# Sixteen weight preparations moved beside the attention, and the rounding of weight sums moved to ScalarE, in a fused attention and two-MLP kernel

**Profile.** The page is one execution under the profiler, slowest core; times in us unless marked ns, Lnnn a source line. Parts: engine busy times, 40 slices in busy tenths (PEclk is TensorE's granted clock), DMA queues, the critical chain, the costliest instruction groups (busy, mean ns, idle before and its releaser), DMA issues. The chain is left out here.

```text
span 896.7 us, 16369 instructions
## 1 busy us (share of the span) xinstructions
PE 858.1 (96%) x6249; PEld 779.1 (87%) x6249; DVE 570.0 (64%) x902; ACT 439.0 (49%) x1069; POOL 287.7 (32%) x295
## 2 busy tenths in 40 slices
PE   8999999999999898978899999999999999999998
PEld 6899998999988887877788878888888888889986
DVE  6744556455454744576547587779767579676763
ACT  6653444344434333334334575657646367464643
POOL 6788014242242669898985000000000000000000
PEclk9999999999999999999999999999999999999999
DMA  9981177459544152323651766444365344454401
GB/s 317 331 194 58 59 225 172 121 162 208 145 132 130 48 163 83 107 83 106 198 191 53 237 198 218 117 117 118 118 192 184 117 118 119 153 150 122 116 1 71
DMA packets 94270, 128.97 MB, mean 144 GB/s; under 512 B 6000, under 2 KB 55024, under 8 KB 94192
## 3 DMA queue, kind: packets, MB, share of 16 engines
q1 hardware_dynamic: 91456, 118.74, 42.3%
q0 software_dynamic: 2736, 9.18, 5.6%
HBM read 102.86 MB, written 25.03 MB: 143 GB/s over the span
## 5 line engine op out<-in xcount | busy, mean ns | idle before, releaser
L1123 ACT ACTIVATE hid<-ps 128x384 f32<-128x384 f32 (+1 forms) x160 | 70.6, 441 | 193.8 <-PE ps L957 193.8
L957 PE MATMUL ps<-x7h,wr 128*128 128x384 f32 x672 | 145.5, 338 | 4.0 <-DVE hid L1528 2.4
L957 PEld LDWEIGHTS ps<-x7h,wr 128*128 128x128 f32 x672 | 121.1, 188 | 21.4 <-DVE hid L1528 3.8
L1528 DVE TENSOR_TENSOR hid<-ps,hid 128x384 f32<-128x384 f32 (+1 forms) x120 | 60.2, 502 | 101.9 <-PE ps L957 101.8
L986 PE MATMUL ps<-w_hi,g2l 128*128 128x512 f32 x288 | 114.1, 396 | 0.0
L986 PE MATMUL ps<-w_lo,g2h 128*128 128x512 f32 x288 | 113.7, 395 | 0.0
L986 PE MATMUL ps<-w_hi,g2h 128*128 128x512 f32 x288 | 112.0, 389 | 0.0
L1073 ACT ACTIVATE ps<-ps,stats 128x64 f32<-128x64 f32 (+1 forms) x196 | 56.5, 354 | 84.7 <-DVE stats L1392 84.7
L957 PE MATMUL ps<-x7l,wr 128*128 128x384 f32 x336 | 85.7, 336 | 0.0
L861 PE MATMUL ps<-xh,wi_hi 128*128 128x384 f32 (+1 forms) x256 | 82.1, 321 | 2.3 <-DVE gl L1517 1.7
L890 PE MATMUL ps<-gh,wo_hi 128*128 128x384 f32 (+1 forms) x256 | 81.8, 320 | 0.0
(11 more groups left out here) (172 smaller groups left out, 2008.1 us busy)
## 6 DMA issues: line engine op xcount, KB each, us to landing
wr<-w_seven SPq DMA_DIRECT2D x168, 256.0 KB, 2.6
qk<-qkx_in SPq DMA_DIRECT2D x20, 512.0 KB, 5.3
raw<-w_in_in SPq DMA_DIRECT2D x16, 512.0 KB, 4.3
w_seven<-prep SPq DMA_DIRECT2D x18, 448.0 KB, 4.1
w_seven<-x SPq DMA_DIRECT2D x28, 256.0 KB, 3.2
qkd<-qkf_in POOLq DMA_DIRECT2D x9, 640.0 KB, 7.1
vb<-vx_in SPq DMA_DIRECT2D x20, 256.0 KB, 4.4
xr<-y_between SPq DMA_DIRECT2D x6, 768.0 KB, 6.5
```

The lines of the kernel that those rows point to most:

```text
L957: mm = MM(ps[:, bank, 0:HN if w < WINDOWS1 else N2], weights_of(hl, kc), xx[:, kc, :], start=(i in (0, 1, 3) and n == 0), stop=(n == 3 * H ...
L1123: nc.scalar.activation(dst, ps[:, 7 if which == 2 else 6, 0:n], ACT.Copy).then_inc(copied, 1)
L1528: nc.vector.tensor_tensor(dst, ps[:, 6 if which == 1 else 7, 0:n], dst, ALU.add).then_inc(added, 1)
```

**Timings so far.**

- time, median of 3 runs: 897.0 us (894.4 to 898.07)
- profiled execution: 898.52 us, span 896.7 us
- mean granted TensorE clock: 0.989
- TensorE matmul busy: 858.1 us, 96%
- VectorE / ScalarE / GpSimd busy: 570.0 / 439.0 / 287.7 us
- GpSimd, the seven preparations in `x`: 44.4 us in all (six groups of seven instructions)
- GpSimd, the nine preparations in `prep`: 45.1 us in all, 128 to 282 us of the span
- ScalarE copy `hid<-ps`, 128x384 (a second form among them): 441 ns, mean of 160
- DMA, mean of the span: 144 GB/s

**Computes.**

```python
B, H, S, D = 4, 8, 576, 64                  # 2304 tokens, 512 features
a = repeat(softmax_attention(mean4(q), mean4(k), mean4(v)), 4) \
    + banded_attention(q, k, v, abs(i - j) < 4)
x = a.transpose(0, 2, 1, 3).reshape(2304, 512)
h = x @ w_in;   x = (h - tanh(h)) @ w_out      # 512 -> 2048 -> 512
h = x @ w2_in;  out = (h * cos(h)) @ w2_out    # 512 -> 2048 -> 512
```

**Modification.** All sixteen preparations go beside the attention, one per unit from unit 11 on. Their raw blocks get a place of their own (`prep_raw`), so that block k+1 can be loaded while block k is stored; the high parts of three raw blocks and of four sums are now formed by two instructions, as are the low parts. The output stage of tiles 0 and 2 moves to the place of `xh0` to make room. In the windows of the first MLP, GpSimd keeps the four sums and the low parts, and ScalarE does the rounding (`sums_high`), behind the window's second tanh. ScalarE takes the window's last copy ahead of its first tanh, and VectorE takes `add(w, 0)` ahead of `g1_lo(2 * w - 2)`. Item 4's output is stored in one piece from the part of `x` that the preparations used.

```diff
-PREP_AT = {u: k for k, u in enumerate((14, 15, 16, 17, 18, 22, 23, 24, 25))}
-PREP_IN = {w: len(PREP_AT) + i for i, w in enumerate((0, 2, 3, 5, 6, 8, 9))}
+PREP_AT = {FIRST + 5 + k: k for k in range(PREPS)}
...
-        stage = at("stage", 164, [P, KC * NT], F32)
+        stages = [at(f"stage{t}", (144, 164, 144, 178)[t], [P, KC * n], F32) for t, n in enumerate(WIDTHS)]
...
-        prep = at("prep", 199, [P, 15, P], F32)
+        prep_raw = at("prep_raw", 168, [P, 4, P], F32)
+        prep = at("prep", 199, [P, 2 * GROUPS7, P], F32)
...
             def load_prep(k):
                 p, kc = k // 2, k % 2
-                sp.wait_ge(prep_stored, prep_signals(k))
...
+                if k > 0:
+                    sp.wait_ge(prep_split, after(k))
...
             sp.wait_ge(gathered, after(NU))
-            sp.wait_ge(prep_stored, prep_signals(len(PREP_AT)))
+            sp.wait_ge(prep_stored, 32 * PREPS)
             load_raw(0)
             load_raw(1)
-            load_prep(len(PREP_AT))
...
-                if w in PREP_IN:
-                    store_prep(PREP_IN[w])
-                    if PREP_IN[w] + 1 < PREPS:
-                        load_prep(PREP_IN[w] + 1)
...
         # ScalarE
+            def sums_high(v):
+                if v < 2:
+                    sc.wait_ge(h_done, after(STEPS - FC + 8 * v + 7))
+                else:
+                    sc.wait_ge(c_done, after(GROUPS7 * (v - 2) + 6))
+                sc.wait_ge(s_sum, after(4 * v + 4))
+                nc.scalar.activation(sums_at(v)[0], raw_sums(v), ACT.Copy).then_inc(s_high, 1)
...
+            sums_high(0)
+            sums_high(1)
             for w in range(WINDOWS1):
...
+                copy_of(w, 3)
+                tanh1(2 * w)
                 if w == 0:
-                    copy_of(w, 3)
-                    tanh1(2 * w)
                     evacuate_out(TILES - 1)
-                else:
-                    tanh1(2 * w)
-                    copy_of(w, 3)
                 tanh1(2 * w + 1)
+                if w + 2 < WINDOWS1:
+                    sums_high(w + 2)
...
         # VectorE
                 if w > 0:
                     g1(2 * w - 1)
-                    g1_lo(2 * w - 2)
...
                 add(w, 0)
+                if w > 0:
+                    g1_lo(2 * w - 2)
...
         # GpSimd
             def prepare(k):
                 gp.wait_ge(prep_ld, 16 * (k + 1))
+                if k > 0:
+                    gp.wait_ge(prep_stored, 32 * k)
...
+            prepare(0)
-            for b, ks in ((2, range(0, 5)), (3, range(5, len(PREP_AT)))):
+            for b, ks in ((2, range(1, 8)), (3, range(8, PREPS))):
                 for f in range(1, FACTOR):
                     add_queries(b, f)
                     add_values(b, f)
-                for k in ks:
+                    prepare(ks[f - 1])
+                for k in ks[FACTOR - 1:]:
                     prepare(k)
-            for v in range(2):
+            for v in range(WINDOWS1):
                 sums_of_weights(v)
-                split_sums(v)
-            for w in range(WINDOWS1 - 2):
-                if w in PREP_IN:
-                    prepare(PREP_IN[w])
-                sums_of_weights(w + 2)
-                split_sums(w + 2)
+                sums_low(v)
```

More of the change, by code:

```diff
@@ L156 @@
 WINDOWS1 = TURNS1 * NP
-WEIGHTS_OF = (1, 3, 4, 5, 6, 7, 2)
+WEIGHTS_OF = (0, 2, 3, 4, 5, 6, 1)
 RINGW = 11
@@ L229, in build @@
         fn1 = [at(f"fn1_{i}", 164 + 2 * i, [P, 2 * HN], F32) for i in range(2)]
-        last_tile = at("last_tile", 178, [P, KC * HN], F32)
         y_rows = [at(f"y_rows{i}", o, [P, 2 * HN], F32) for i, o in enumerate((140, 194, 160, 162))]
@@ L269, in build @@
         y = nc.dram_tensor("y_between", (P, KC, T), F32, kind="Internal").ap()
-        w2s = nc.dram_tensor("w2_seven", (NP, GROUPS7 + 1, P, 2, HALF, P), F32, kind="Internal").ap()
+        w2s = nc.dram_tensor("w2_seven", (NP, GROUPS7, P, 2, HALF, P), F32, kind="Internal").ap()
         ps = ctx.enter_context(nc.psum_tensor("ps", [P, 8, 512], F32))
@@ L305, in build @@
         c_done, copied, added = sem("c_done"), sem("copied"), sem("added")
-        raw_ld, s_sum, s_split = [sem(f"raw_ld{i}") for i in range(2)], sem("s_sum"), sem("s_split")
+        raw_ld, s_sum, s_high, s_split = [sem(f"raw_ld{i}") for i in range(2)], sem("s_sum"), sem("s_high"), sem("s_split")
         t1_summed, x1h_done, x1l_done = sem("t1_summed"), sem("x1h_done"), sem("x1l_done")
@@ L433, in sums_at, with raw_sums @@
             return both
+        def raw_sums(v):
+            return raw[v % 2][:, :, :].rearrange("p (n c) (f x) -> p n (c f) x", n=2, f=2)
         def weights1(v, i, hl, kc):
@@ L468, in rows_at @@
         def rows_at(t, j):
[L469 to L477, removed]
+            if t < TILES:
+                return stages[t][:, j * WIDTHS[t]:(j + 1) * WIDTHS[t]]
+            return dead_x[:, j, :] if t < ITEMS - 1 else y_rows[j][:, :]
         def stored_upto(item):
-            return 16 * (item + 1) + 16 * (KC - 1) * max(0, item - TILES + 1)
+            return 16 * (item + 1) + 16 * (KC - 1) * (item == ITEMS - 1)
         def wi_hi_of(n, kc):
@@ L570, in store_y @@
                 if t < TILES:
-                    rows = stage[:, 0:KC * WIDTHS[t]] if t < TILES - 1 else last_tile[:, :]
-                    sp.dma_start(y[:, :, tokens], rows.rearrange("p (a n) -> p a n", a=KC)).then_inc(y_stored, 16)
+                    sp.dma_start(y[:, :, tokens], stages[t][:, :].rearrange("p (a n) -> p a n", a=KC)).then_inc(y_stored, 16)
                 elif t < ITEMS - 1:
[L574 to L578, removed]
+                    sp.dma_start(y[:, :, tokens], dead_x).then_inc(y_stored, 16)
                 else:
@@ L581, in store_y @@
                         sp.dma_start(y[:, j, tokens], y_rows[j][:, :]).then_inc(y_stored, 16)
-            def prep_signals(k):
-                return 32 * k + 32 * max(0, k - len(PREP_AT))
             def load_prep(k):
                 p, kc = k // 2, k % 2
-                sp.wait_ge(prep_stored, prep_signals(k))
[L591 to L595, removed]
+                if k > 0:
+                    sp.wait_ge(prep_split, after(k))
+                sp.dma_start(prep_raw[:, :, :].rearrange("p (h f) n -> p h (f n)", h=2),
+                             w2_in[:, 2 * p * P:2 * (p + 1) * P].rearrange("(h c p) n -> c p h n", h=2, p=P)[kc]).then_inc(prep_ld, 16)
             def store_prep(k):
@@ L599, in store_prep @@
                 sp.wait_ge(prep_split, after(k + 1))
[L600 to L603, removed]
-                    else:
-                        for z in range(2):
-                            sp.dma_start(w2s[p, 4 * z:4 * z + 4, :, hl, kc, :].rearrange("g p n -> p g n"),
-                                         dead_x[:, 2 - 2 * hl + z, :].rearrange("p (g n) -> p g n", n=P)).then_inc(prep_stored, 16)
+                for hl, first in enumerate((GROUPS7, 0)):
+                    sp.dma_start(w2s[p, :, :, hl, kc, :].rearrange("g p n -> p g n"),
+                                 prep[:, first:first + GROUPS7, :]).then_inc(prep_stored, 16)
             def load_x2(t):
@@ L615, in load_x2 @@
                     sp.wait_ge(y_stored, stored_upto(ITEMS - 2))
-                    sp.wait_ge(prep_stored, prep_signals(PREPS))
+                    sp.wait_ge(prep_stored, 32 * PREPS)
                 if t > 1:
@@ L1064, in _ @@
             for s in (exped, evacuated, hi_act, xh_done, f_done, gh_done, ev_act, a_done, n_done, copied, f2_done, g2h_done, x7h_done, ev2_act,
-                      x1h_done, f1_done, g1h_done, w2_hi_done):
+                      x1h_done, f1_done, g1h_done, w2_hi_done, s_high):
                 sc.sem_inc(s, CREDIT)
@@ L1096, in split_x @@
                     sc.wait_ge(gathered, after(units_for(t, kc)))
+                if kc == 0 and t == 2:
+                    sc.wait_ge(y_stored, stored_upto(0))
                 if kc == 0 and t >= 2:
@@ L1151, in x1_hi @@
                     sc.wait_ge(t1_summed, after(4 * t + (0, 0, 3, 2, 1, 0, 4)[i]))
-                if i == 0 or i > 2:
+                if t == 0 and i == 0:
                     sc.wait_ge(gathered, after(NU))
+                    sc.wait_ge(y_stored, stored_upto(2))
                 nc.scalar.activation(x1h[i][:, :, :], block1_of(t, i), ACT.Copy).then_inc(x1h_done, 1)
@@ L1211, in evacuate_out @@
                     sc.wait_ge(o_done, after(row_count(t, j)))
[L1212 to L1217, removed]
+                    nc.scalar.activation(rows_at(t, j), ps[:, j, 0:rows_at(t, j).shape[-1]], ACT.Copy).then_inc(ev_act, 1)
+            def sums_high(v):
[5 more added lines that the diff above has]
+                nc.scalar.activation(sums_at(v)[0], raw_sums(v), ACT.Copy).then_inc(s_high, 1)
             def w2_high(c):
@@ L1611, in evacuate_out @@
                     ve.wait_ge(o_done, after(row_count(t, KC - 1 if t == ITEMS - 1 else j)))
[L1612 to L1617, removed]
```

(26 more changed lines are left out.)

**After the run.** The kernel now needs 1.2% more time.

| | before | after |
|---|---|---|
| time, median | 895.93 us (894.4 to 898.07, 4 runs) | 906.71 us (906.2 to 908.57, 4 runs) |
| ratio after / before | | 1.0122, 95% interval 1.0094 to 1.0151 |
| span of the profiled execution | 896.7 us | 905.4 us |
| mean granted TensorE clock | 0.989 | 0.983 |
| GpSimd busy | 287.7 us | 258.8 us |

The account below looks back on a forecast made before the run. TensorE was taken to bound the kernel, least well used from 300 to 440 us. Waits 12.3 and 2 us plus clock 4.5 us, less 2 us for late loads, gave 17 us: 880 us, 8 times in 10 between 871 and 892.

Parts of the forecast that it names:

- the 2 us for late loads beside the attention: Beside the attention: seven more preparations, about 8 MB and 40 us of GpSimd, were allowed 2 us against the gains.
- what the clock gives back in the windows: From 300 to 440 us: the lowered clock costs up to 8.6 us; half, put at 4.5 us, should return.
- The strongest way to the other side: Attention and first windows: held-up loads and ScalarE's delayed copies add 20 us of waits, ending at 900 us; slower: 0.06.
- 12.3 + 2 + 4.5 = 18.8 us: First MLP's windows: waits for GpSimd's low parts 12.3 us, ScalarE's waits 2 us, returning clock 4.5 us, all saved.
- the two terms of waits: First MLP's windows: TensorE's 12.3 us of waits for GpSimd's low parts go, and 2 us of those for ScalarE.
- the waits for GpSimd's low parts (12.3 us): From 300 to 440 us: TensorE's five waits for the low parts of the weights' sums, 12.3 us, taken as gone.
- The window of about 11 us: First MLP: GpSimd's 13.8 us with a preparation exceeds a window of about 11 us; the change leaves 6.2 us.
- The 2 us for ScalarE: First MLP's windows: taking the last copy ahead of the tanh saves 2 of TensorE's 7.6 us of waits for ScalarE's copies.
- 1.2 us a window of harmless work: First MLP's windows: ScalarE gets a copy of 1,024 columns, about 1.2 us, while busy only a third to two fifths.

**Why the prediction was wrong.**

It was wrong in direction: 880 us was forecast, 906.7 us was measured, against 895.9 us before. The term of its sum that turned the outcome is the 2 us for late loads beside the attention.

**The main cause.** The prediction allowed 2 us for late loads beside the attention, where seven more preparations were to be put. The stretch up to the first product of the first MLP's windows, which holds the attention, grew by 26.5 us, from 305.2 to 331.7 us. TensorE waited 17.8 us in it for the attention's values, for which it had not waited at all: its idle time there grew by 17.5 us. The other 9.0 us are its clock: the same 3,286 matmuls took 304.7 us of busy time in place of 295.7, at a mean granted clock of 0.96 in place of 1.00 (0.93 from 100 to 250 us). The prediction counted what the clock gives back in the windows, and nothing for what new pauses would cost of it. By the Trainium skill ("TensorE: Matmul & The Clock Gate", Part 1) the full clock is given for activity and taken back when the engine idles; the trace agrees, since the kernel in which both causes below are cured, with 3.6 us of these waits left, has 1.00, 0.97 and 1.00 in the three stretches of 50 us where the change has 0.93.

**What made the values late** are two causes. One is order. SyncE issued the values behind a store that waits for GpSimd's preparation, and the preparation stood in GpSimd's order behind an accumulated load of queries, before which GpSimd waited 17.4 us for the plain load that it adds to. With the first preparation of each batch moved ahead of that load alone, the first product came at 321.9 us and the kernel took 897.5 us. The other is bytes: each preparation puts 2 x 448 KB of stores and a load of 256 KB in front of the values' 256 KB. With one group in seven stored (such a kernel leaves out most of the second MLP's weights and serves as a measurement alone), the first product came at 321.6 us and the kernel took 892.9 us. With both edits it came at 309.3 us and the kernel took 884.8 us. That 22.4 of the 26.5 us go with these two edits shows the causes. In the traces each alone gives 9.8 and 10.1 us; by the medians, from 906.7 us, order alone gives 9.2 us, bytes alone 13.8 us and both 21.9 us, so the bytes weigh more. They do so in two ways that no run parts: they stand in front of the values, and they lengthen GpSimd's wait for its next raw block (6.0 us in place of 3.8), so that SyncE is held longer. By the Trainium skill ("DMA: Bandwidth & Descriptors", Queues, rings and completion order) SyncE's transfers share one row of rings, and each DMA engine takes their descriptors in ring order. The trace agrees in part: a load of values that was issued at the same time landed after 11.3 us behind stores of 448 KB and after 9.7 us behind stores of 64 KB. In the kernel before, issued 4.3 us earlier, it took 4.4 us; the rest of that difference isn't explained by the stores.

**The strongest way to the other side** was named, with 900 us and a chance of 0.06 for slower: preparations one per unit, each waiting for the store before it, hold up loads, and ScalarE, blocked on the second window's sums, delays the first copies. Both happened, with 17.8 us of new waits for loads and 4.4 us for ScalarE; the 900 us counted such waits alone, and the 9.0 us of the slower clock came on top, for 906.7 us. What was wrong was the weight. The prediction's 2 us came from the amount of work (8 MB, 40 us of an idle engine), though the cost was in what stands behind that work in two in-order queues. Putting the values ahead of the preparation on SyncE didn't help: the wait went to the next unit's queries and keys, 18.5 us, and the kernel took 906.6 us.

**The windows of the first MLP (the turns).** The prediction gave them 12.3 + 2 + 4.5 = 18.8 us (its 4.5 is half of 8.6, which is 4.3), and they gained 18.0 us, from 197.9 to 179.9 us. That this fits so well is luck in part: 9.9 us of it are idle time, where the two terms of waits had 14.3, and 8.1 us are the clock, where the prediction had 4.5. That the waits for GpSimd's low parts (12.3 us) go was right: none was left in the turns. (The window of about 11 us against which the prediction held GpSimd's work was 12.4 us on average in the kernel before, 197.9 us by 16.) The clock came back, to 1.00 from 350 us on. The 2 us for ScalarE went the other way, its waits growing from 7.6 to 12.0 us, 7.9 of them in one wait at the first window; with the rounding for window 1 moved behind the third copy the turns took 176.5 us in the trace, though the time, 905.8 us, isn't separated from 906.7.

**ScalarE's rounding** was counted as part of the relief of GpSimd, with 1.2 us a window of harmless work (three times its 0.44 us are 1.3; it measured 1.05 us). In truth the relief came from the preparations alone: with the rounding left on GpSimd the turns took 176.3 us, less than the change's 179.9, and the kernel 906.4 us. With the rounding on ScalarE and the preparations left in the windows the kernel took 911.2 us, the slowest of all, because ScalarE then waits for GpSimd's sums (32.2 us) in front of copies that TensorE needs.

**What stays open.** Why the turns keep to about 184.5 us with four and three late preparations, where none gives 176.3, wasn't settled; nor was the part of spacing in the 12.1 us that the kernel with two moved preparations gained. Of the 4.1 us of the attention that both cures leave, 1.6 us are longer matmul time and 2.5 us idle time, with one wait of 3.6 us for values; why that wait stays wasn't traced. Nor was it settled why a twelfth and a thirteenth early preparation cost the attention 6 and 4 us, the thirteenth at a later place than its own.

**What to carry to other kernels.**

Before work is moved beside another stage because an engine idles there, look at the in-order queues that the work passes, and ask for each what stands behind it and whether that wait has slack: here seven preparations cost 26.5 us beside the attention, while two of them cost nothing there and made the kernel 1.0% faster (888.1 us). A wait handed from a helper that runs ahead to an engine that serves the critical one becomes a wait of the critical engine. And the best split of such work between two stages is found by moving it one piece at a time: ten, eleven, twelve and thirteen early preparations gave 893.3, 888.1, 890.4 and 892.6 us, of which the second and third aren't separated by their intervals.

**What the runs showed of the hardware.**

Large stores in front of a small load in one issuing queue delay the load's landing even where its issue isn't held: issued at 131.8 and 131.9 us, a load of 256 KB landed after 11.3 us behind two stores of 448 KB and after 9.7 us behind two of 64 KB. The medians over all 20 such loads don't show this (6.4 and 6.3 us; 4.4 us in the kernel before). Four TensorE waits of 3.3 to 5.4 us between 130 and 300 us went with a mean granted clock of 0.93 from 100 to 250 us and 0.97 in the 50 us behind, and the same 3,286 matmuls took 9.0 us more of busy time. Stores of 448 KB issued by GpSimd took it 0.96 us each (median) to issue, against SyncE's 0.50 us.
